# Weights of the second feed-forward: summed, rounded and split earlier in each pair's work

## What was changed

- At the border: the low parts of x for products 3 and 6 go from VectorE (tiles 41, 42) to GpSimd (tiles 41, 43). The low parts of the weights of pair 0 are made at tiles 42 and 43 instead of 43 and 44; those of pair 1 leave the tiles (45, 46) for pair 0's work. The high and low part of w_out for pair 0 are made in tiles 43 (ScalarE) and 45 (GpSimd) instead of in pair 0, and the first copy of a product (`keep(0, 0)`) goes into tile 47.
- In each pair q: GpSimd makes the sums of pair q + 2 behind the third `g2_low` of pair q, instead of those of pair q + 1 at the head of pair q. ScalarE makes the high parts of pair q + 1 in two pieces around the first tanh of pair q, instead of between the third and the fourth. VectorE makes the low parts of pair q + 1 in two pieces, one behind the first hidden tile and one behind the first subtraction, instead of before the last one.

```diff
--- before.py
+++ after.py
@@ -429,17 +429,17 @@
 
         X_HIGHS = [(0, 4), (0, 2), (0, 5), (0, 1), (0, 7), (0, 3), (0, 6),
                    (1, 2), (1, 5), (1, 1), (1, 4), (1, 7), (1, 3), (1, 6)]
-        X_LOWS_POOL = [(0, 5), (0, 2)]
-        X_LOWS_DVE = [(0, 4), (0, 1), (0, 7), (0, 3), (0, 6), (1, 1), (1, 4), (1, 7), (1, 3), (1, 5), (1, 6), (1, 2)]
+        X_LOWS_POOL = [(0, 5), (0, 2), (0, 3), (0, 6)]
+        X_LOWS_DVE = [(0, 4), (0, 1), (0, 7), (1, 1), (1, 4), (1, 7), (1, 3), (1, 5), (1, 6), (1, 2)]
         X_SUMS_DVE = [(0, 4), (0, 6), (0, 3), (0, 1), (0, 7)]
         X_SUMS_POOL = [(1, 1), (1, 4), (1, 7), (1, 3), (1, 6)]
         X_TERMS = {1: ((0, 0), ALU.add, (1, 1)), 3: ((0, 1), ALU.subtract, (1, 1)), 4: ((0, 0), ALU.subtract, (1, 0)),
                    6: ((0, 0), ALU.add, (0, 1)), 7: ((1, 0), ALU.add, (1, 1))}
         ACT_X_AT = {21: (0, 4), 22: (0, 2), 36: (0, 5), 38: (0, 1), 39: (0, 7), 40: (0, 3), 41: (0, 6)}
-        DVE_X_AT = {23: (0, 4), 39: (0, 1), 40: (0, 7), 41: (0, 3), 42: (0, 6)}
-        POOL_X_AT = {37: (0, 5), 38: (0, 2)}
+        DVE_X_AT = {23: (0, 4), 39: (0, 1), 40: (0, 7)}
+        POOL_X_AT = {37: (0, 5), 38: (0, 2), 41: (0, 3), 43: (0, 6)}
         POOL_WS_AT, ACT_WS_AT = {39: 0, 42: 1}, {42: 0, 44: 1}
-        DVE_WS_AT = {43: (0, 0), 44: (0, 1), 45: (1, 0), 46: (1, 1)}
+        DVE_WS_AT = {42: (0, 0), 43: (0, 1)}
         X1_SUMS_IN = {1: (1, 4), 2: (7, 3), 3: (6,)}
         X1_HIGHS_IN = {2: (2, 5, 1), 3: (4, 7), 4: (3, 6)}
         X1_LOWS_IN = {3: (1,), 4: (4, 7), 5: (3, 5), 6: (6,), 7: (2,)}
@@ -802,16 +802,19 @@
                     x_low_part(*POOL_X_AT[n])
                 if n in POOL_WS_AT:
                     weight_sums(POOL_WS_AT[n])
+                if n == N1 - 3:
+                    out_low(0)
             for q in range(QUADS):
-                if 2 <= q + 1 < QUADS:
-                    weight_sums(q + 1)
                 g2_low(q, 0)
                 g2_low(q, 1)
-                out_low(q)
+                if q > 0:
+                    out_low(q)
                 g2_low(q, 2)
+                if q + 2 < QUADS:
+                    weight_sums(q + 2)
+                g2_low(q, 3)
                 for name in X1_SUMS_IN.get(q, ()):
                     x_sum(name)
-                g2_low(q, 3)
 
 
         @block.scalar
@@ -963,10 +966,12 @@
                     wait_output(act, N1 - NF + 1)
                 act.activation(X_HI[p][name], X_SUMS[p][name], ACT.Copy).then_inc(xh_done, 1)
 
-            def weight_highs(q):
+            def weight_highs(q, part):
                 land, high = raw[q % 2], wi_hi[q % 2]
-                act.wait_ge(ws_done, 3 * q + 3)
-                act.activation(high[:, UP:WI], wi_sum[q % 2][:, UP:WI], ACT.Copy).then_inc(wi_hi_done, 1)
+                if part == 0:
+                    act.wait_ge(ws_done, 3 * q + 3)
+                    act.activation(high[:, UP:WI], wi_sum[q % 2][:, UP:WI], ACT.Copy).then_inc(wi_hi_done, 1)
+                    return
                 act.activation(high[:, 0:D2].rearrange("p (t f) -> p t f", t=2), land[:, 0:2, 0:P],
                                ACT.Copy).then_inc(wi_hi_done, 1)
                 act.activation(high[:, D2:UP].rearrange("p (t f) -> p t f", t=2), land[:, 2:4, P:D2],
@@ -975,6 +980,15 @@
             def out_high(q):
                 act.wait_ge(wo_in[q % 2], 16 * (q // 2 + 1))
                 act.activation(wo_hi[q % 2][:, :, :], wo_raw[q % 2][:, :, :], ACT.Copy).then_inc(wo_hi_done, 1)
+
+            def keep(q, i):
+
+                act.wait_ge(m_done, 7 * q + (1, 2, 5)[i])
+                if i == 2:
+                    act.wait_ge(c_done, 5 * q + 2)
+                elif q >= 1:
+                    act.wait_ge(c_done, 5 * (q - 1) + 2 - i)
+                act.activation(m_sb[i][:, :], m_y if i == 1 else m_x, ACT.Copy).then_inc(m_copied, 1)
 
             def tile1(n):
                 a, b, c, lin, h = f_a[n % 2], f_b[n % 2], f_c[n % 2], f_t[n % 2], h_ps[n % 4]
@@ -992,12 +1006,17 @@
                 if n in ACT_X_AT:
                     x_high(*ACT_X_AT[n])
                 if n in ACT_WS_AT:
-                    weight_highs(ACT_WS_AT[n])
+                    weight_highs(ACT_WS_AT[n], 0)
+                    weight_highs(ACT_WS_AT[n], 1)
+                if n == N1 - 5:
+                    out_high(0)
                 if n >= 1:
                     g_high(n - 1)
                 if n == 1:
                     round_weights(PRELOAD + 2)
 
+                if n == N1 - 1:
+                    keep(0, 0)
                 act.wait_ge(w_done, n + 1)
                 act.activation(c, b, ACT.Ln, bias=coef[:, 6:7]).then_inc(ln_done, 1)
                 act.wait_ge(ln_done, n + 1)
@@ -1047,15 +1066,6 @@
             other_half(HALVES - 1)
             tile1(2)
 
-            def keep(q, i):
-
-                act.wait_ge(m_done, 7 * q + (1, 2, 5)[i])
-                if i == 2:
-                    act.wait_ge(c_done, 5 * q + 2)
-                elif q >= 1:
-                    act.wait_ge(c_done, 5 * (q - 1) + 2 - i)
-                act.activation(m_sb[i][:, :], m_y if i == 1 else m_x, ACT.Copy).then_inc(m_copied, 1)
-
             def tanh(q, gi):
                 act.wait_ge(c_done, 5 * q + READY[gi])
                 if 4 * q + gi >= 2:
@@ -1082,23 +1092,28 @@
                 if n in ROUND_AT:
                     round_weights(ROUND_AT[n])
             for q in range(QUADS):
-                keep(q, 0)
+                more = 2 <= q + 1 < QUADS
+                if q > 0:
+                    keep(q, 0)
                 keep(q, 1)
                 if q == 0:
                     g_high(N1 - 1)
+                if more:
+                    weight_highs(q + 1, 0)
                 tanh(q, 0)
                 if q == 0:
                     x2_raw(2, 0)
+                if more:
+                    weight_highs(q + 1, 1)
                 keep(q, 2)
                 tanh(q, 1)
                 g2_high(q, 0)
                 if q == 0:
                     x2_raw(2, 2)
-                out_high(q)
+                else:
+                    out_high(q)
                 tanh(q, 2)
                 g2_high(q, 1)
-                if 2 <= q + 1 < QUADS:
-                    weight_highs(q + 1)
                 tanh(q, 3)
                 g2_high(q, 2)
                 g2_high(q, 3)
@@ -1382,6 +1397,8 @@
                 dve.tensor_tensor(v_sb[:, :], m_sb[0][:, :], m_x, ALU.subtract)
                 before_hidden(q, 0)
                 dve.tensor_tensor(h_sb[0][:, :], m_x, m_sb[1][:, :], ALU.subtract).then_inc(c_done, 1)
+                if q + 1 < QUADS:
+                    weight_lows(q + 1, 0)
                 dve.wait_ge(m_done, 7 * q + 5)
                 dve.tensor_tensor(u_sb[:, :], m_sb[0][:, :], m_x, ALU.subtract).then_inc(c_done, 1)
                 dve.wait_ge(c_done, 5 * q + 2)
@@ -1390,6 +1407,8 @@
                 sub(q, 0)
                 if q == 0:
                     x2_raw(2, 1)
+                if q + 1 < QUADS:
+                    weight_lows(q + 1, 1)
                 dve.wait_ge(m_done, 7 * q + 6)
                 dve.wait_ge(m_copied, 3 * q + 3)
                 before_hidden(q, 2)
@@ -1401,9 +1420,6 @@
                 before_hidden(q, 3)
                 dve.tensor_tensor(h_sb[3][:, :], v_sb[:, :], m_y, ALU.add).then_inc(c_done, 1)
                 sub(q, 2)
-                if 2 <= q + 1 < QUADS:
-                    weight_lows(q + 1, 0)
-                    weight_lows(q + 1, 1)
                 sub(q, 3)
                 for name in X1_LOWS_IN.get(q, ()):
                     x_low_part(1, name)

```

## What the kernel has to compute

```python
# attention: 2 x 8 heads, 768 tokens, head width 64; mask by nearest centroid
scores = where(q_assign == k_assign, scale * q @ k.T, -1e9)
x = softmax(scores) @ v                    # -> (1536, 512)
# first feed-forward
h = x @ w_in
g = (a0 + a1*h + a2*h2 + a3*h3) / (1 + |b0|*|h| + |b1|*h2 + 1e-6)
x = g @ w_out
# second feed-forward
h = x @ w_in
g = h - tanh(h)
out = g @ w_out
```

## Baseline

| what | value |
|---|---|
| median of 3 runs | 886.28 us (883.74 to 888.17) |
| profiled execution | 885.26 us, span 883.5 us |
| PE busy | 795.4 us (90%) |
| PEld busy | 703.4 us (80%) |
| DVE busy | 634.0 us (72%) |
| ACT busy | 553.7 us (63%) |
| POOL busy | 388.7 us (44%) |

### Profiler output for the unedited kernel

One profiled execution on the slowest core, in us unless ns is written; L12 is line 12 of the kernel. 1 busy time (PEld: TensorE's weight loads), 2 busy tenths in 40 slices (PEclk: granted clock), 3 DMA queues, 4 the chain that ended last, 5 costly groups with the idle time before them and its releaser, 6 DMA issues.

```text
span 883.5 us, 12003 instructions
## 1 busy us (share of the span) xinstructions
PE 795.4 (90%) x4114; PEld 703.4 (80%) x4114; DVE 634.0 (72%) x937; ACT 553.7 (63%) x1076; POOL 388.7 (44%) x396
## 2 busy tenths in 40 slices
PE   8999999999999999999999987877777777777777
PEld 7899999999887888888888776776767667766776
DVE  6889898988879999887799983555554454444443
ACT  6788888889988888866686763343333343333333
POOL 4345556555844222222234425554444444444432
PEclk9999999999999999999999999888898898898899
DMA  8468567755234200000001100011111131111001
GB/s 185 103 151 208 140 164 153 181 120 149 60 91 143 72 1 1 0 1 1 1 24 48 49 24 25 28 44 49 47 48 48 47 120 47 48 48 48 25 24 72
DMA packets 68557, 62.71 MB, mean 71 GB/s; under 512 B 30704, under 2 KB 54800, under 8 KB 68496
## 3 DMA queue, kind: packets, MB, share of 16 engines
q1 hardware_dynamic: 68352, 61.91, 26.1%
q10 hardware_dynamic: 144, 0.03, 0.0%
HBM read 37.78 MB, written 3.19 MB: 46 GB/s over the span
## 4 chain that ended last, share of the span: by engine, by line
PE 72%; DVE 20%; ACT 3%; issue 2%; POOL 2%; DMA 0%; SPq 0%; DVEq 0%; POOLq 0%; ACTq 0%
PE h_ps L1640 16%; PE y_ps L1605 10%; PE h_ps L1587 10%; PE y_ps L1661 8%; PE s_ps L1507 6%; PE pt_ps L1518 6%; PE h_ps L1661 6%; PE pv_ps L1541 6%; DVE h_sb L1369 4%; DVE wi_lo L1284 3%; DVE wi_lo L1288 2%; DVE f_a L1323 1%; DVE wi_lo L1290 1%; DVE f_bc L1325 1%; DVE f_t L1327 1%
## 5 line engine op out<-in xcount | busy, mean ns | idle before, releaser
L796 POOL TENSOR_TENSOR g_lo<-h_sb,g_hi 128x384 fp32r<-128x384 f32 x64 | 73.9, 1156 | 186.9 <-ACT g_hi L1069 186.9
L749 POOL TENSOR_TENSOR g_lo<-f_t,g_hi 128x512 fp32r<-128x512 f32 x48 | 62.4, 1301 | 178.9 <-ACT g_hi L937 178.9
L1640 PE MATMUL h_ps<-xc_hi,wi_hi 128*128 128x384 f32 x160 | 64.9, 406 | 68.7 <-DVE wi_lo L1290 68.7
L1219 DVE TENSOR_TENSOR pt_lo<-pt_ps,pt_hi 128x384 fp32r<-128x384 f32 x192 | 98.1, 553 | 23.0 <-ACT pt_hi L859 21.7
L1640 PEld LDWEIGHTS h_ps<-xc_hi,wi_hi 128*128 128x128 f32 x160 | 36.9, 230 | 78.5 <-DVE wi_lo L1290 74.8
L859 ACT ACTIVATE pt_hi<-pt_ps 128x384 fp32r<-128x384 f32 x192 | 83.7, 489 | 24.7 <-PE pt_ps L1518 24.4
L1206 DVE TENSOR_REDUCE nmax<-s_ps 128x1 f32<-128x768 f32 x96 | 90.7, 945 | 1.9 <-PE s_ps L1507 1.8
L852 ACT ACTIVATE probs<-s_ps,nmax 128x768 f32<-128x768 f32 x96 | 86.9, 905 | 3.6 <-DVE nmax L1206 3.6
L1518 PE MATMUL pt_ps<-ident,probs 128*128 128x128 f32 x576 | 80.0, 275 | 2.3 <-DVE pt_lo L1219 1.4
L1069 ACT ACTIVATE g_hi<-h_sb 128x384 fp32r<-128x384 f32 x64 | 33.4, 524 | 73.7 <-DVE h_sb L1369 73.7
L1382 DVE TENSOR_TENSOR v_sb<-m_sb,h_ps 128x384 f32<-128x384 f32 x16 | 8.9, 554 | 96.2 <-PE h_ps L1640 96.2
(11 more groups left out here) (205 smaller groups left out, 2333.4 us busy)
## 6 DMA issues: line engine op xcount, KB each, us to landing
raw<-in_moe_w_in_dram SPq DMA_DIRECT2D x16, 512.0 KB, 3.4
wo_raw<-in_moe_w_out_dram SPq DMA_DIRECT2D x16, 512.0 KB, 3.4
ka<-qk_b SPq DMA_DIRECT2D x31, 192.0 KB, 3.5
w_raw<-in_moe_w_in_dram SPq DMA_DIRECT2D x16, 256.0 KB, 3.5
w_raw<-in_moe_w_out_dram SPq DMA_DIRECT2D x16, 256.0 KB, 4.5
raw_qk<-in_q_dram SPq DMA_DIRECT2D x16, 192.0 KB, 4.1
raw_qk<-in_k_dram SPq DMA_DIRECT2D x16, 192.0 KB, 4.7
qa<-qk_lo SPq DMA_DIRECT2D x16, 192.0 KB, 3.9
```

Of the source, the lines that this page charges most:

```text
L796: pool.tensor_tensor(g2_lo[q % 2][:, gi, :], h_sb[gi][:, :], g2_hi[q % 2][:, gi, :].bitcast(F32), ALU.subtract).then_inc(g2_lo_done, 1)
L1219: dve.tensor_tensor(pt_lo[k // HT % 2][at], pt_ps[h][:, 0:HALF].rearrange("p (c q) -> p c q", c=HT), pt_hi[k // HT % 2][at].bitcast(F32), ...
L1640: last = pe.matmul(cut(bank, p), w[b][:, at:at + P], x[p][name][:, j], start=(name not in (6, 7) and j == 0 and t == 0), stop=(j == 1 and ...
```

## On the chip

Faster: a run takes 10.1% less time than it did.

The changed kernel takes 796.53 us (795.11 to 797.8), against 886.83 us of the kernel before beside it: ratio 0.8986, 95% interval 0.8956 to 0.9016, or 90 us less. The profiled execution has a span of 793.7 us, 89.8 us shorter than before.

A forecast was written before the change was run, and what follows sets the result against it. TensorE was taken to bound the second feed-forward, with gaps on wi_lo; a pair falling from 22.9 to 17.2 us saves 80 us over 14 pairs, less 6 for sums of x: 886.3 - 80 + 6 = 812 us, range 796 to 836.

The forecast's parts named there:

- Which wait would go: TensorE's waits for wi_lo before the first product of 14 pairs, 68.7 us in all, should go.
- 4.9 us of idle time for each gap: TensorE's idle time before h_ps L1640, ending on the last wi_lo: 4.9 us in each of 14 pairs.
- 2.2 us for a granted clock of 0.50 behind it: Matmuls behind each gap run at half clock for about 4 us, losing some 2.2 us per pair.
- the gaps which remain would be short enough to keep the clock held: On TensorE after the change: the clock stays high if the gaps that remain are short.
- what remains of a pair: A pair of the second feed-forward should fall from 22.9 to 17.2 us, 5.7 us in each of 14.
- a loop through all engines: From product six through h, tanh, g and next weights to the next product six: 15.7 us, 17.2 with waits and contention.
- 80 less 6: Forecast saving: 5.7 us in each of 14 pairs, 80 us, with 6 us given back for sums of x.
- VectorE's idle time before `v`: The low parts move a pair ahead, into VectorE's idle time before L1382 and L1386.
- The 6 us given back for the sums of x: In pairs where GpSimd also makes sums of x, 6 us of the saving are lost.
- The border was counted as nothing: At the border, some low parts move to GpSimd; this was counted as no change in time.
- The way to the other side: Late sums hold ScalarE's high parts ahead of tanh, gaps and slow clock stay, GpSimd blocks VectorE: 892 us; slower 0.03.
- the 2.52 us subtraction: On VectorE, low parts queue after a subtraction that takes 2.52 us beside GpSimd's wo_lo of 2.38 us.

## Looking back

### Why the prediction was right, and where its terms were off

The prediction was faster, 812 us with a range of 796 to 836 us. The measured 796.5 us lies at the lower edge, 0.5 us inside the range: the forecast gain was 74 us, the measured one 90. Which wait would go, and that the clock would come back with it, was right; what a pair costs after that was too high by 1 us in each.

**The main cause is the place of the low weights in VectorE's queue.** In the kernel before, TensorE stood idle for 68.7 us before the first product of 14 pairs, until the low weights of that pair were done, and ran at a granted clock of 0.50 for about 4.5 us behind such a wait. They were queued behind the last hidden tile and the third subtraction. With the changed kernel's low weights alone (of pairs 2 to 15) put back there, its sums, its high parts and its border kept, the time went from 796.5 to 893.2 us and the idle time on the low weights to 77.6 us, although the high parts had been ready 9.8 us before.

The early place is not enough by itself, though. In the kernel before, the high parts came late too, and the low weights started only 2.0 us behind the last of them; in one pair (ScalarE's last high part, VectorE's first low part):

```profile
643.06 0.40 ACT L972 ACTIVATE wi_hi<-raw 128x256 fp32r<-128x256 f32 x1
```

```profile
645.45 1.48 DVE L1284 TENSOR_TENSOR wi_lo<-wi_sum,wi_hi 128x1280 fp32r<-128x1280 f32 x1
```

So the high parts have to move as well, and they bring nothing without the early place, as the 893.2 us show. (The early place with late high parts wasn't tried: VectorE would wait for ScalarE's high parts, those would stand behind a tanh that needs VectorE's next hidden tile, and neither could go on.) The sums moved by only one operation of GpSimd. In the kernel before, those of the next pair were done at 654.5 us and the first tanh began at 656.4 us, in time for early high parts; whether their move was needed wasn't tested.

**Idle time and clock.** The prediction counted 4.9 us of idle time for each gap and 2.2 us for a granted clock of 0.50 behind it. From pair 1 to pair 15 the traces split their 85.8 us into 59.7 us of idle and 26.1 us of busy time, for the same 1093 matmuls. With 24 more matmuls put into each gap of the kernel before, the clock stayed at 1.00, 23 matmuls ran where 13 had, and the kernel took 862.2 instead of 886.3 us. So some 24 to 26 us of the 90 are the clock's: 1.7 to 1.9 us for each of 14 gaps, a little under the 2.2 estimated. The Trainium skill ("TensorE: Matmul & The Clock Gate", What's actually happening) states two levels, 1.2 and 2.4 GHz, set by how busy the engine has been; the granted clocks of 0.50 behind a gap and 1.00 behind the filler are these two. That the gaps which remain would be short enough to keep the clock held: 0.99 from pair 1 to pair 15 after.

**The step that was mis-sized is what remains of a pair.** The prediction put a loop through all engines (the sixth product of a pair, its hidden tile, the operations behind it, the next sums, high and low weights, and the sixth product of the next pair) at 15.7 us, added 1.5 us for waits and contention and took the 17.2 us for every pair. Pairs 9 to 15 after take 16.23 us, close to TensorE's own 15.8 (its busy time in such a pair is 15.99). There the loop does not bind: the hidden tile at its end was ready at 726.2 us, and the sixth product began at 727.0 us, 0.75 us later. With 16.23 us from pair to pair this puts the loop itself at 15.5 us, near the 15.7 of the prediction. The sums took 1.30, 1.29 and 0.75 us and the large low part 1.49 us, as they do undisturbed, so nothing came on top. The 0.24 us in which TensorE still stands in each of these pairs end on the low part of w_out, which GpSimd makes in 2.4 us behind the second low part of g. The pairs 9 to 15 fell from 22.75 to 16.23 us, 6.5 us each where 5.7 were forecast. From pair 1 to pair 15 that makes 85.8 us, against 80 less 6.

In a few earlier pairs the loop did bind, and there it was nearly as long as predicted. TensorE waited for the hidden tile at its end (`h_sb L1406`) in four pairs, 1.8 us in all; in pairs 4, 5 and 6:

```profile
591.82 0.45 PE L1656 MATMUL h_ps<-xc_hi,wi_hi 128*128 128x384 f32 x1 [0.81 <-DVE h_sb L1406]
608.80 0.44 PE L1656 MATMUL h_ps<-xc_hi,wi_hi 128*128 128x384 f32 x1 [0.23 <-DVE h_sb L1406]
625.79 0.45 PE L1656 MATMUL h_ps<-xc_hi,wi_hi 128*128 128x384 f32 x1 [0.37 <-DVE h_sb L1406]
```

These starts are 17.0 us apart. VectorE makes low parts of x there, beside GpSimd's third low part of g (1.58 us instead of 1.02) and first weight sum (2.0 instead of 1.30). The contention is real, but it belongs to the pairs with this work and not to all 14.

The prediction also placed the low weights in VectorE's idle time before `v` (the difference behind the third product) and before `u` (the one behind the fifth). By the code the first piece stands before `u` and the second before the third hidden tile. The idle time before these two fell, over pairs 1 to 15, from 37.5 to 3.6 us and from 23.0 to 9.3 us.

**The 6 us given back for the sums of x were mostly paid by the kernel before as well.** Pairs 1 to 8 after average 16.96 us, 0.73 above 16.23, which is 5.1 us in all. But before, they averaged 23.32 us against 22.75, 4.0 us, so this costs the change only about 1 us. What does cost is one pair that was not foreseen: where the first outputs are copied, the pair takes 19.82 us after and took 21.99 before, so it gained 2.2 us where its neighbours gained 6.5. TensorE stands 2.3 us there, and the clock falls for some matmuls (0.72 over 6.2 us). The trace puts this wait down to a low part of g that ended at 666.83 us, but that is the third of its pair, and this chunk needs only the first. The copy out of the bank that the chunk writes ended at 666.72 us, and the matmul began at 666.87 us: by the code, that copy is what it waited for.

**The border was counted as nothing.** Alone on the kernel before, its moves gave 2.4 us (883.8 us, ratio 0.9956 to 0.9988); put back on the kernel after, they cost 1.2 us (797.7 us), hardly more than the spread of the runs. So most of the 3.9 us gained ahead of pair 1 are not the border's. The wait of 3.5 us for the low part of w_out before pair 0's chunk did go, but the first v of pair 0 comes 1.6 us later.

**The way to the other side** was that late sums would hold ScalarE ahead of tanh and keep the gap. ScalarE does wait for the sums, 35.2 us in total. In pairs 9 to 15 this costs TensorE nothing: its only wait there is the 0.24 us for the low part of w_out. In the four pairs in which the loop bound, the sums and high parts are in the chain of waits, and what is left of a gap there is 0.2 to 0.8 us, not 5.

**Who holds whom.** The prediction read the 2.52 us subtraction as blocked by GpSimd's wo_lo. With two GpSimd operations swapped (on the kernel with late low weights), the third subtraction took 0.54 us and the second, now beside wo_lo, 2.43 us, and the kernel got 12.3 us faster. The Trainium skill ("SBUF — State Buffer", Who interferes with whom) says that a VectorE operation with two inputs in SBUF contends with a GpSimd operation that reads SBUF, through an exclusive lock, while one with at most one SBUF input, outside the two-port modes, does not. These traces agree: the subtraction, with two inputs in SBUF, took 2.4 to 2.5 us beside the low part of w_out, and a hidden tile with one input in PSUM, begun at 620.32 us inside a sum of GpSimd that ran from 619.86 to 621.15 us, took 0.55 us as elsewhere.

### What to carry to other kernels

When a tensor engine waits once in each iteration for something small, look where that thing stands in its engine's queue, not only when its inputs are ready: with the high parts made early, the low weights could have begun 9.8 us before they did. Then move what it needs as well: in the kernel before, the low weights started only 2.0 us behind the last high part. Price a gap of some microseconds with the slow matmuls behind it as well; filling it with idle work is a cheap test that separates the two, and here it gave back 24 us without moving anything. When a wait is taken away, take the new length from the busiest engine and check every loop of dependences beside it, but add contention only in the iterations where the operations concerned really stand beside each other; and subtract a "give back" only if the kernel before did not pay it too.

### What the runs showed of the hardware that was not expected

Useless work made the kernel faster: 336 matmuls more, 24.0 us less. And moving a GpSimd operation out of VectorE's way moved the hold instead of removing it: the third subtraction went from 2.51 to 0.54 us, the second from 0.55 to 2.43, and a low part from 1.48 to 2.28 us, so that the swap gave 12.3 us instead of 19 or more.
